# First expert layer with both parts of x side by side, and y summed by quarters

### Which function is being tuned?

```python
# x: (1536, 512), E = 8 experts, F = 1024
for e in range(E):
    mask = e_idx == e                      # the expert of a token: argmax of x @ w_gate
    h = np.maximum(x[mask] @ w1[e], 0.0)
    ye = h @ w2[e]
    out[mask] = gate_w[mask, None] * eom[mask, e, None] * ye
# then the gated layer: ((x @ w_a) * (x @ w_b)) @ w_out, 1536 wide inside
```

### Which lines change?

`hidden` now issues two matmuls for each of the 4 blocks where it issued three: the high weights against 448 columns (high and low part of x), into both halves of PTP's bank, and the low weights against the 224 columns of x's high part. The two halves have then to be added: ScalarE copies the right half out of PSUM (HR), VectorE adds it to the left half (HF, in SBUF), and relu's high and low parts are made from HF. `hidden` of the unit after next waits for this sum where it waited for the low part. The windows XW become the halves of one buffer XB. When an expert ends, each quarter of y is copied and summed once its own last matmul is done (`y_part`) where all four waited for the last; the copies share two buffers where they had four, and they come ahead of the slot's chunk. VectorE's low part of chunk u + 7 becomes that of chunk u + 6, with one fewer made ahead of the experts.

```diff
@@ -85,7 +85,8 @@
 
 
         at_fr = [640]
-        XW = [[take_fr(KC, TW) for _ in range(2)] for _ in range(2)]
+        XB = [take_fr(KC, 2 * TW) for _ in range(2)]
+        XW = [[xb[:, :, n * TW:(n + 1) * TW] for n in range(2)] for xb in XB]
         HB = [take_fr(2 * TW) for _ in range(3)]
         HS = [[hb[:, n * TW:(n + 1) * TW] for n in range(2)] for hb in HB]
         X2S = [take_fr(KC, 512) for _ in range(2)]
@@ -155,11 +156,14 @@
         ROWS = [AR[:, a_yt + i * DM:a_yt + (i + 1) * DM] for i in range(NT)]
 
 
-        YL = [AR[:, (o := take(TW)):o + TW] for _ in range(4)]
+        YL, HR = ([AR[:, (o := take(TW)):o + TW] for _ in range(2)] for _ in range(2))
 
         mx, best, pos, tile_of, row_of, den, osel, eom = (AR[:, (o := take(NT)):o + NT] for _ in range(8))
+        a_hf = at[0]
         eq, lex = (carve(AR, take(NT * E), [NT, E]) for _ in range(2))
         from_tile, in_tile = carve(AR, take(NT * (NT + 1)), [NT, NT + 1]), carve(AR, take(NT * NT), [NT, NT])
+        assert at[0] - a_hf >= 2 * TW
+        HF = [AR[:, a_hf + n * TW:a_hf + (n + 1) * TW] for n in range(2)]
         tile_starts = AR[:, (o := take(NT + 1)):o + NT + 1]
         rows_c = AR[:, (o := take(P)):o + P]
         w8 = AR[:, (o := take(E)):o + E]
...
@@ -682,20 +691,29 @@
 
             def copy_y(e):
 
-                act.wait_ge(y_ps, (e + 1) * KF)
                 for m in range(4):
-                    need(act, y_sum, 4 * e - 3 + m)
-                    act.activation(YL[m], BANK[m][:, TW:2 * TW], ACT.Copy).then_inc(y_low, 1)
+                    if m < 3:
+                        act.wait_ge(y_part, 3 * e + m + 1)
+                    else:
+                        act.wait_ge(y_ps, (e + 1) * KF)
+                    need(act, y_sum, 4 * e - 1 + m)
+                    act.activation(YL[m % 2], BANK[m][:, TW:2 * TW], ACT.Copy).then_inc(y_low, 1)
 
             def slot(u):
                 if u < UNITS:
                     act.wait_ge(h_ps, u + 1)
-                    need(act, y_ps, u - 2)
-                    act.activation(HS[u % 3][0], PTP[:, u % 2, 0:TW], ACT.Relu).then_inc(h_hi, 1)
+                    need(act, h_sum, u - 1)
+                    act.activation(HR[u % 2], PTP[:, u % 2, TW:2 * TW], ACT.Copy).then_inc(h_right, 1)
+                if u % KF == 1 and u > KF:
+                    copy_y(u // KF - 1)
+                if u < UNITS:
                     if 1 <= u <= 5:
                         copy_tile(2 * u)
                     if u + 7 < NCE + 6:
                         chunk_high(u + 7)
+                    act.wait_ge(h_sum, u + 1)
+                    need(act, y_ps, u - 2)
+                    act.activation(HS[u % 3][0], HF[u % 2], ACT.Relu).then_inc(h_hi, 1)
                     e = u // KF
                     if e < E - 1 and u % KF in window_parts(e):
                         if e == 0 and u % KF == 6:
@@ -708,8 +726,6 @@
                             if e and k == 0:
                                 act.wait_ge(h_ps, e * KF)
                             window_high(e + 1, k, at)
-                if u % KF == 1 and u > KF:
-                    copy_y(u // KF - 1)
 
             for u in range(UNITS + 2):
                 slot(u)
...
@@ -932,7 +951,7 @@
                  dve.tensor_copy(TB[:, E + NX:E + 2 * NX], item_e), dve.tensor_copy(TB[:, E + 2 * NX:E + 3 * NX], item_ok))
             dve.engine_nop().then_inc(tables, 1)
 
-            for c in range(EARLY, 7):
+            for c in range(EARLY, 6):
                 chunk_low(c)
             dve.wait_ge(gates_ps, 1)
             total(gate_c, SP[1][:, 1, 0:2 * NT].rearrange("p (t c) -> p t c", c=2)).then_inc(gates_read, 1)
@@ -953,32 +972,41 @@
             for k in range(KC):
                 window_low(0, k, ds(0, TW))
 
-            def copy_y(e):
-
-                at = window_of(e)
+            def copy_y(e, at):
+
                 for m in range(4):
                     dve.wait_ge(y_low, 4 * e + m + 1)
-                    tt(YT[:, m, at], BANK[m][:, 0:TW], YL[m], ALU.add).then_inc(y_sum, 1)
+                    tt(YT[:, m, at], BANK[m][:, 0:TW], YL[m % 2], ALU.add).then_inc(y_sum, 1)
+
+            def hidden_sum(n, done):
+                tt(HF[n], PTP[:, n, 0:TW], HR[n], ALU.add).then_inc(done, 1)
 
             def relu_low(n, s, done):
-                dve.scalar_tensor_tensor(out=HS[s][1], in0=PTP[:, n, 0:TW], scalar=0.0, in1=HS[s][0].bitcast(f32),
+                dve.scalar_tensor_tensor(out=HS[s][1], in0=HF[n], scalar=0.0, in1=HS[s][0].bitcast(f32),
                                          op0=ALU.max, op1=ALU.subtract).then_inc(done, 1)
 
             def slot(u):
+                ends = u % KF == 1 and u > KF
+                if ends:
+                    at = window_of(u // KF - 1)
                 if u < UNITS:
+                    dve.wait_ge(h_right, u + 1)
+                    need(dve, h_lo, u - 1)
+                    hidden_sum(u % 2, h_sum)
+                if ends:
+                    copy_y(u // KF - 1, at)
+                if u < UNITS:
+                    if 1 <= u <= 5:
+                        copy_tile(2 * u + 1)
+                    if u + 6 < NCE + 6:
+                        chunk_low(u + 6)
                     dve.wait_ge(h_hi, u + 1)
                     relu_low(u % 2, u % 3, h_lo)
-                    if 1 <= u <= 5:
-                        copy_tile(2 * u + 1)
-                    if u + 7 < NCE + 6:
-                        chunk_low(u + 7)
                     e = u // KF
                     if e < E - 1 and u % KF in window_parts(e):
                         at = window_of(e + 1)
                         for k in window_parts(e)[u % KF]:
                             window_low(e + 1, k, at)
-                if u % KF == 1 and u > KF:
-                    copy_y(u // KF - 1)
 
             for u in range(UNITS + 2):
                 slot(u)
...
@@ -1178,15 +1209,17 @@
             def block_of(w, o):
                 return tuple(x[:, o:o + P] for x in w)
 
-            def hidden(w, n, xw, ready=None):
+            def hidden(w, n, xb, ready=None):
 
                 for k in range(KC):
                     if ready:
                         ready(k)
-                    last = product(PTP[:, n, 0:TW], block_of(w, k * 256 + n * P), [x[:, k, :] for x in xw], k == 0, k == KC - 1)
+                    wh, wl = block_of(w, k * 256 + n * P)
+                    pe.matmul(PTP[:, n, 0:2 * TW], wh, xb[:, k, :], start=k == 0, stop=False)
+                    last = pe.matmul(PTP[:, n, 0:TW], wl, xb[:, k, 0:TW], start=False, stop=k == KC - 1)
                 return last
 
-            def outputs(w, n, h, first, last, ready=None):
+            def outputs(w, n, h, first, last, ready=None, part=None):
 
                 for m in range(4):
                     if ready:
@@ -1194,6 +1227,8 @@
                     wh, wl = block_of(w, n * 512 + m * P)
                     pe.matmul(BANK[m][:, 0:2 * TW], wh, h, start=first, stop=False)
                     ins = pe.matmul(BANK[m][:, 0:TW], wl, h[:, 0:TW], start=False, stop=last)
+                    if part and m < 3:
+                        ins.then_inc(part, 1)
                 return ins
 
             x_transpose(0)
@@ -1203,8 +1238,8 @@
                 if u < UNITS:
                     e, f = u // KF, u % KF
                     wait_split(pe, a_chunk(u // 2))
-                    need(pe, h_lo, u - 1)
-                    hidden(ring(a_chunk(u // 2)), u % 2, XW[e % 2],
+                    need(pe, h_sum, u - 1)
+                    hidden(ring(a_chunk(u // 2)), u % 2, XB[e % 2],
                            (lambda k: pe.wait_ge(xw_lo, KC * e + k + 1)) if f == 0 else None).then_inc(h_ps, 1)
                     if 1 <= u <= 5:
                         x_transpose(2 * u)
@@ -1218,7 +1253,8 @@
                         pe.wait_ge(gates_read, 1)
                         pe.wait_ge(tables, 1)
                     outputs(ring(b_chunk(n // 2)), n % 2, HB[n % 3], f == 0, f == KF - 1,
-                            (lambda m: pe.wait_ge(y_sum, 4 * e - 3 + m)) if f == 0 and e else None).then_inc(y_ps, 1)
+                            (lambda m: pe.wait_ge(y_sum, 4 * e - 3 + m)) if f == 0 and e else None,
+                            y_part if f == KF - 1 else None).then_inc(y_ps, 1)
 
             for u in range(UNITS + 2):
                 slot(u)
...
```

More of the change, by code:

```diff
@@ L300, in lsh_attention_moe_kernel @@
         h_ps = sem("hidden_unit")
+        h_right = sem("hidden_right_half_copied")
+        h_sum = sem("hidden_halves_added")
         h_hi = sem("hidden_high_part")
@@ L303, in lsh_attention_moe_kernel @@
         y_ps = sem("expert_output_unit")
+        y_part = sem("expert_output_part")
         y_low = sem("y_low_half_copied")
@@ L311, in lsh_attention_moe_kernel @@
         cl_h = sem("extra_hidden")
+        cl_hright = sem("extra_hidden_right_half_copied")
+        cl_hsum = sem("extra_hidden_halves_added")
         cl_hhi = sem("extra_hidden_high_part")
```

(18 more changed lines are left out.)

### What does the profiler show before the change?

How to read it: one execution, slowest core, us unless ns; L and a number is a source line. 1 busy time by engine, 2 the same in 40 slices (tenths; PEclk the granted TensorE clock), 3 DMA queues, 4 the chain that set the end, 5 groups by cost and what they waited for, 6 DMA issues and landing times.

```text
span 825.8 us, 13504 instructions
## 1 busy us (share of the span) xinstructions
PE 761.9 (92%) x4518; PEld 676.1 (82%) x4518; DVE 513.8 (62%) x1017; ACT 417.7 (51%) x720; POOL 171.8 (21%) x224
## 2 busy tenths in 40 slices
PE   2599999999999985899999998899999999999994
PEld 1498889898889874889999998788888888888883
DVE  2498888888888977667766665433345342544222
ACT  1477777777777762455665554332333333432210
POOL 6435344353354253500000000000001000010001
PEclk9999999999999997799999999899999999999997
DMA  4432222222222212846655664323224322342001
GB/s 114 122 86 72 69 77 67 70 80 71 71 76 64 66 63 67 292 166 200 204 186 198 204 190 147 103 77 128 77 102 133 123 88 91 99 157 76 1 1 51
DMA packets 66292, 89.36 MB, mean 108 GB/s; under 512 B 6848, under 2 KB 48832, under 8 KB 66240
## 3 DMA queue, kind: packets, MB, share of 16 engines
q1 hardware_dynamic: 62784, 79.25, 31.3%
q0 software_dynamic: 3456, 9.44, 3.5%
HBM read 74.52 MB, written 6.29 MB: 98 GB/s over the span
## 4 chain that ended last, share of the span: by engine, by line
PE 77%; DVE 10%; ACT 4%; issue 4%; DMA 1%; SPq 1%; POOL 1%; DVEq 0%; POOLq 0%; ACTq 0%
PE PTP L1175 34%; PE SP L1175 12%; PE SP L1195 6%; PE OT L1118 6%; PE PTP L1132 6%; PE SP L1090 5%; DVE FR L819 3%; PE SP L1196 3%; PE PRB L1062 2%; DVE AR L840 2%; ACT FR L634 2%; PE OT L1103 2%; PE PRB L1073 2%; DVE FR L803 1%; ACT FR L655 1%
## 5 line engine op out<-in xcount | busy, mean ns | idle before, releaser
L1175 PE MATMUL PTP<-FR 128*128 128x512 f32 (+1 forms) x1632 | 303.2, 339 | 8.8 <-DVE FR L860 8.8
L860 DVE TENSOR_TENSOR FR<-AR,FR 128x1024 fp32r<-128x1024 f32 (+3 forms) x195 | 180.6, 950 | 185.1 <-ACT FR L655 155.8
L1175 PEld LDWEIGHTS PTP<-FR 128*128 128x128 f32 x1632 | 257.1, 193 | 44.9 <-issue 8.4
L655 ACT ACTIVATE FR<-AR 128x1024 fp32r<-128x1024 f32 x114 | 118.1, 1051 | 1.8 <-POOL AR L532 1.8
L819 DVE TENSOR_TENSOR FR<-PTP,FR 128x384 fp32r<-128x384 f32 x192 | 97.9, 552 | 20.0 <-ACT FR L634 17.2
L634 ACT ACTIVATE FR<-PTP 128x768 fp32r<-128x768 f32 x96 | 78.0, 813 | 61.7 <-PE PTP L1132 61.7
L605 POOL DMA_INDIRECT out_dram<-AR x12 | 11.8, 985 | 465.3 <-DVE AR L1019 463.5
L1175 PE MATMUL SP<-FR 128*128 128x512 f32 x432 | 103.6, 389 | 0.0
L625 ACT ACTIVATE AR<-SP,AR 128x768 f32<-128x768 f32 x96 | 95.7, 997 | 8.1 <-DVE AR L813 8.1
L840 DVE TENSOR_REDUCE AR<-SP 128x1 f32<-128x768 f32 x96 | 91.0, 948 | 14.1 <-PE SP L1090 14.1
L1090 PE MATMUL SP<-FR 128*128 128x384 f32 x384 | 85.1, 343 | 11.9 <-DMA FR<-FR 11.8
(11 more groups left out here) (97 smaller groups left out, 706.0 us busy)
## 6 DMA issues: line engine op xcount, KB each, us to landing
AR<-in_moe_w_dram SPq DMA_DIRECT2D x64, 512.0 KB, 3.5
AR<-in_moe_w_a_dram SPq DMA_DIRECT2D x18, 512.0 KB, 3.4
AR<-in_moe_w_b_dram SPq DMA_DIRECT2D x18, 512.0 KB, 3.5
AR<-in_moe_w_out_dram SPq DMA_DIRECT2D x18, 512.0 KB, 4.3
FR<-FR SPq DMA_DIRECT2D x32, 192.0 KB, 2.5
AR<-in_q_dram SPq DMA_DIRECT2D x16, 192.0 KB, 2.4
AR<-in_k_dram SPq DMA_DIRECT2D x16, 192.0 KB, 2.4
AR<-in_v_dram SPq DMA_DIRECT2D x16, 192.0 KB, 2.3
```

The costliest lines, as they stand in the source:

```text
L655: act.activation(ring(c)[0], RAW[c % NRAW], ACT.Copy).then_inc(chunk_hi, 1)
L860: return dve.tensor_tensor(out, a, b, op)
L1175: ins = pe.matmul(ps, l, r, start=first and m == 0, stop=last and m == 2)
```

### How long did it take before?

| | before |
|---|---|
| median of 3 runs | 827.11 us (826.66 to 827.55) |
| the profiled execution's own time; its span | 827.44 us; 825.8 us |
| mean granted TensorE clock | 0.978 |
| busy over the span: PE, PEld, DVE, ACT | 761.9, 676.1, 513.8, 417.7 us |
| busy in 420 to 440 us: PE, PEld, DVE, ACT | 19.55, 18.98, 14.26, 11.39 us |
| granted clock: 334 to 337, 337 to 340, 340 to 343 us | 0.50, 0.57, 1.00 |
| granted clock: 512 to 516, 516 to 520, 520 to 524, 524 to 528 us | 1.00, 0.64, 0.51, 1.00 |

### What happened to the run time?

New time over old: 0.9878, so faster.

The changed kernel takes 817.38 us (median of 4 runs, 816.32 to 817.84) against 827.33 us before (4 runs): 0.9878 of the time, 95% interval 0.9861 to 0.9895. The profiled execution took 817.84 us, with a span of 816.0 us.

What follows compares the result with a forecast made beforehand. TensorE was taken to set the pace from 334 to 513 us; gains of 5.6, 2.8, 1.0 and 0.9 us sum to 10.3, less 0.3 kept for a late border, giving 817.0 us, between 813.5 and 821.0.

Steps and rivals of the forecast that it cites:

- The pairs: First layer in the experts: four pairs replace twelve products, 0.09 us less per unit, 5.6 us over 64 units.
- The borders: Seven borders between experts: TensorE's 3.2 us idle for sums of y shrinks by copying quarters when ready, 2.8 us back.
- The start: Ahead of the first window: one of VectorE's three low parts moves behind it, first matmul 1.0 us earlier.
- The end of the experts: After the last unit: copies and sums trail TensorE by about 0.9 us, not 1.8; 0.9 of 4.81 us idle back.
- The favourable case: End of the experts: shorter idle time keeps the clock high, 2.5 us more back, 814.5 us; chance one in six.
- The rival: VectorE falls behind: Expert units: VectorE, 95% full, also waits for ScalarE (0.43 us); unit 2.81 us, about 838 us; slower overall given 0.04.
- 0.3 kept back: Borders between experts: 0.3 us held back from the summed gain for a late border.

### Why was the prediction right in the total, and where two of its terms were wrong?

The kernel became 9.95 us faster (827.33 to 817.38 us), 0.4 us from the forecast of 817.0. Two causes carry it, and each was also run without the other. In the first layer the high weights are used once for 448 columns, so a plain unit of the experts takes 2.51 us instead of 2.60. And y is read out quarter by quarter, ahead of the other work of VectorE and ScalarE, so the seven borders between experts take 2.51 us instead of 3.28. With only the reading of y changed the kernel took 0.9932 of the time before (0.9912 to 0.9953), with plain units at 2.60 and borders at 2.60 us. With only the pairs it took 0.9971 (0.9959 to 0.9984), with plain units at 2.51 and borders at 3.42. The total was near partly by luck: two errors cancelled.

**The pairs: 5.6 us forecast, right.** The forecast priced a pair (448 columns, then 224) by the same pair in the second layer, 0.31 us, against twelve products in 1.34 us. The trace after has 1.25 us for the four pairs. Of the 9.98 us that the expert matmuls became shorter, 4.76 are the borders (7 x 0.68) and 5.22 are left for the units. The 0.38 us missing from 5.6 are the clock, but for 0.03. In both kernels the experts' matmuls start at a granted clock of 0.50 (the 1.2 GHz level). Before the change it rose at 339.6 us, which the mean of 0.57 for 337 to 340 us gives. After the change it was 0.50 up to 339 us, and then (PE, PEld, DVE, ACT, POOL busy, then clock, DMA share, GB/s):

```profile
339.00:342.00 3.00, 3.00 (x23) 2.93 (x22) 2.25 (x5) 2.66 (x5) 1.88 (x2) 0.92 0.92 304
```

So it rose at 339.5 us. The matmuls had started 0.83 us earlier, but the clock rose at nearly the same time, and the low clock lay over 6.2 us of expert matmuls instead of 5.5. Half of the difference is 0.35 us, an estimate from the two clock levels, which fits what is missing.

**The borders: 2.8 us forecast, 4.8 measured.** The step that was mis-sized is the size of the wait. It was taken from the column of idle time (3.2 us for seven borders, 0.46 each), but the distance between units was 3.28 us at a border against 2.60 in a plain unit: 0.68. Idle time counts from the modelled end of the last matmul, and that matmul's 0.27 us contain 0.17 in which the next one would long have started (224-column matmuls follow each other at 0.10 us in the chain of waits). A wait breaks this overlap, so each costs about 0.2 us more than its idle time. That the waits would go was right, but the forecast's time for it was not: it had the last sum 2.2 us behind the hidden unit before, and the trace after has it done 2.7 us behind. With two buffers the third copy waits for the first sum; with the new reading of y and four buffers it was 2.35 us. TensorE wants this last sum only at 3.4 us, so the error cost nothing.

The forecast put the gain down to the quarters. With the pairs and all of y awaited at the old place the borders took 3.42 us, with all of y awaited at the new place 2.80, and with the quarters as well 2.51: 0.62 us by the order, 0.29 by the quarters. Nearly all of the 0.29 us is the third quarter, late for want of a buffer, so most of what the quarters gain here makes up for having two buffers where there were four.

**The start: 1.0 us forecast, 0.83 measured.** VectorE makes two chunk low parts instead of three ahead of the first window, and the first matmul starts at 333.27 instead of 334.10 us. The chunk before stood on that path for 1.13 us (3.49 us for three, 2.36 for two), and the work ahead of it ended 0.23 us later in this execution. The start itself varies by more than that, so the better measure is the time from the first of these low parts to the first expert matmul: 5.22 and 5.23 us in the two kernels with three of them, 4.17 to 4.41 in the five with two. The term was right.

**The end of the experts: 0.9 us gain forecast, 1.64 us loss measured.** This step was wrong, in its reading of the path. The forecast took the four copies and sums for what TensorE waits for. In the trace before they ended at 515.3 us, but the gated layer's first high part started at 516.7: in between stand the branches that jump over the unused extra windows. The chain of waits of the kernel before, at this place (start us, us, what):

```profile
513.37 0.12 PE SP L1196
...
514.06 0.05 ACTq L371
...
514.24 0.38 ACT AR L688
514.62 2.00 issue
516.62 0.04 ACT AR L741
516.66 0.07 issue
516.73 0.62 ACT FR L746
```

ScalarE's queue had reached its branch at 514.06, 0.6 us behind the last matmul, and its next instruction came at 516.62, 2.56 us later. Earlier sums on VectorE could not shorten this. With the new reading of y alone the idle time was 4.91 us, so nothing was gained. With the whole change it was 6.45 us, for two reasons. ScalarE reaches its branch 0.95 us behind the last matmul instead of 0.6, since with two buffers for y its third and fourth copy wait for sums: 0.36 us. And VectorE's branch took 2.87 us where it had taken 0.60. The new sums lengthen each extra window on VectorE, and the code skipped went from 231 to 325 instructions. With only three levels of extra windows (160 instructions) the branch took 0.60 us again and the idle time was 5.21 us, 1.24 less, which shows this part. VectorE's sums and its branch are now what TensorE waits for, and there the quarters do help: with all of y awaited at the new place the idle time was 7.33 us, 0.88 more. The Trainium skill, in "Runtime: NRT & Kernel Launch", section "Instruction fetch mechanics", says that instructions are fetched ahead in sequence, and that a taken branch to a target outside the two pages held has to wait until its page is fetched. VectorE's 0.60 us against 2.87 to 3.72 agrees with that: it was short in the three kernels that skip 231 instructions or fewer and long in the four that skip 325. With the branch 112 instructions later and the same code skipped it was the 3.72 us, so the place counts as well as the amount (one execution). ScalarE's took 2.56 to 2.72 us in all seven, also where it skipped only 197, so where the limit lies can't be told from these runs. That it is the fetch itself that takes the time was argued, not isolated; that the time lies between the branch and the next instruction is what the traces show.

**The clock behind the experts: no forecast in the main case, 0.56 us gained.** The favourable case (a shorter idle time, and a clock that stays high) did not come: TensorE idled longer, not shorter. The granted clock of the kernel after around the gated layer's start (PE, PEld, DVE, ACT, POOL busy, then clock, DMA share, GB/s):

```profile
503.00:507.00 4.00, 0.00 (x0) 0.00 (x0) 0.71 (x2) 0.62 (x3) 0.00 (x0) 0.97 0.05 14
507.00:511.00 4.00, 1.89 (x5) 1.53 (x6) 2.50 (x4) 2.19 (x4) 0.00 (x0) 0.50 0.45 133
511.00:515.00 4.00, 4.00 (x14) 3.15 (x13) 0.00 (x0) 0.79 (x2) 0.00 (x0) 0.68 0.00 0
```

It fell to 0.50 (the 1.2 GHz level) while TensorE idled and rose again at 513.6 us. In both kernels the low stretch lasted 6.8 us, but before 5.6 us of it lay over matmuls and now 4.5, since more of it passed idle. From the first matmul of the gated layer to the end the time is 0.56 us shorter, half of that difference. This holds in all seven kernels: the stretch takes 306.25 to 307.65 us, and less half of the low clock's time over its matmuls it is 304.6 to 304.7 us in each. The low clock itself lasted from 3.4 us (with the new reading of y alone) to 10.2 us (with the pairs alone); what decides that is open.

**The rival: VectorE falls behind, not seen.** The forecast's strongest case against the change was a unit of 2.81 us with VectorE 95% full. It is 85% full (17.07 of 20 us), and TensorE has no wait for it in a plain unit. The load was over-estimated at 2.38 us a unit, against 17.07 / 20 x 2.51 = 2.14: durations were added up (in 420 to 440 us they do add up to 19.0 us, 2.38 a unit), but neighbouring instructions overlap in the records. VectorE does wait for ScalarE's copy of the right half (0.68 us below), but TensorE doesn't wait for VectorE. The timeline of the kernel after, in one slot:

```profile
398.94 0.39 DVE L879 TENSOR_TENSOR AR<-PTP,AR 128x224 f32<-128x224 f32 x1 [0.68 <-ACT AR L706]
...
399.24 1.22 DVE L879 TENSOR_TENSOR FR<-AR,FR 128x1024 fp32r<-128x1024 f32 x1
...
400.38 0.38 DVE L985 SCALAR_TENSOR_TENSOR FR<-AR,FR 128x224 fp32r<-128x224 f32 x1
```

The sum of 0.39 us is followed 0.30 us later, the chunk of 1.22 us after 1.14.

The sum of the terms as forecast was 10.3 us less 0.3 kept back; as measured it is 0.83 + 5.22 + 4.76 - 1.64 + 0.56 = 9.73 us of span (start, units, borders, end of the experts, gated layer). The borders were forecast 2.0 us too small and the end 2.5 us too good: that is what cancelled.

### What carries over to other kernels?

Price a change to a matmul stream from the same pattern of matmuls elsewhere in the trace, and a wait from the distance between repeated units, not from the idle column. Copies that free a PSUM bank belong ahead of work with slack on the engines that make them: their place in the order was worth twice as much here as finer signals, and most of what the finer signals gave made up for sharing two buffers. A buffer taken away from such copies comes back as a wait: look at the third copy. Where a stretch starts at the low clock, part of an earlier start is lost again. Where a stretch ends in a branch, look in the chain for the sequencer's line and the issue time behind it, and ask how much code the change adds to what is skipped: even code that is never run can cost time.

### What did the runs show of the hardware that was not expected?

- A forward branch was followed by the engine's next instruction after 0.60 us or after 2.87 to 3.72 us on VectorE, and after 2.56 to 2.72 us on ScalarE. SyncE's branch past its shorter windows took about 0.5 us in every kernel.
- With VectorE's branch 112 instructions later and the same code skipped it took 3.72 us instead of 2.87 (one execution).
- The granted clock at the end of the attention rose at nearly the same time in both kernels (339.6 and 339.5 us), though the experts' matmuls began 0.83 us earlier after the change. In the gated layer, half of the time that the low clock lay over matmuls explains the length of the stretch to 0.1 us in all seven kernels.
